# Low parts of the first expert's weights moved from GpSimd to VectorE and behind the tables, maxima scaled inside their reduction, and a new order of the last attention steps

### What does this kernel compute?

```python
scores = scale * q @ k.T + bias          # 4 batches, 8 heads, 768 rows, 64 columns
scores = where(keep, scores, -1e9)
a = exp(scores - max(scores)); a = a / (sum(a) + 1e-9)
x = (a @ v)                              # -> 3072 tokens x 512
logits = x @ w_gate; e = argmax(logits)  # 8 experts
x = gate_w * relu(x @ w1[e]) @ w2[e]     # w1 512 x 1024, w2 1024 x 512
h = x @ w_in                             # 512 x 2048
out = (P(h) / Q(h)) @ w_out              # cubic over quadratic
```

### What was edited?

The low parts of expert 0's first layer (chunks 0 and 1) are computed by VectorE, in eight pieces of 128x512 at the end of eight of its steps. Those of the second layer (chunks 2 and 3) are computed by GpSimd in one operation of 128x2048 each, after the tables are ready and the first tile of tokens is transposed; the loads of expert 1's first two chunks follow them. The reduction for the maxima now scales by -0.125 and takes the minimum, so that the separate scaling goes, and ScalarE waits for each head's own maximum. VectorE normalises a tile one step earlier, the first two queries are turned through another PSUM bank, and the step of tile 22 has an order of its own on three engines.

```diff
@@ GpSimd
-            def low_parts(c, pieces):
+            def low_chunk(c):
                 pool.wait_ge(chunk_in[c % 2], 16 * (c // 2 + 1))
                 pool.wait_ge(hi_in[c], 16)
-                for n in pieces:
-                    at = c * CH + n * CH // 4
-                    ins = pool.tensor_tensor(w_lo[:, at:at + CH // 4], stage[:, c % 2, n * CH // 4:(n + 1) * CH // 4],
-                                             w_hi[:, at:at + CH // 4].bitcast(F32), ALU.subtract)
-                    if n == 3:
-                        ins.then_inc(chunk_ready, 1)
-
-            LOW_AT = {(1, 0): (0, 0), (1, 2): (0, 2), (1, 4): (1, 0), (2, 0): (1, 2), (2, 2): (2, 0), (2, 4): (2, 2), (3, 0): (3, 0),
-                      (3, 2): (3, 2)}
+                pool.tensor_tensor(w_lo[:, c * CH:(c + 1) * CH], stage[:, c % 2, :], w_hi[:, c * CH:(c + 1) * CH].bitcast(F32),
+                                   ALU.subtract).then_inc(chunk_ready, 1)
@@ batch
-                    if (b, i) in LOW_AT:
-                        c, n = LOW_AT[b, i]
-                        low_parts(c, (n, n + 1))
-                        if n == 2 and c < 2:
-                            next_part(c + 2)
+                    if (b, i) in ((1, 4), (3, 0)):
+                        next_part(2 if b == 1 else 3)
@@ after the batches
+            pool.wait_ge(slot_ready, NT // 2)
+            pool.wait_ge(tab_ready, 1)
+            pool.wait_ge(xg_ps, 1)
+            settle(pool)
             for c in range(2):
+                low_chunk(c + 2)
                 pool.wait_ge(chunk_ready, c + 3)
                 fetch(c, expert_src(1)[c], XK[c])
-            pool.wait_ge(slot_ready, NT // 2)
-            pool.wait_ge(xg_ps, 1)
-            settle(pool)
             weight_set(1, 1, expert_src(1), XK, expert_src(2), XK)
@@ ScalarE: evac_q, exps, act_steps
-                src = O_ps if later(b) or i > 0 else X_ps
+                src = O_ps if b * QT + i > 2 else X_ps
-                act.wait_ge(negmax, u + 1)
                 for m in heads:
                     c = ORDER[m]
+                    act.wait_ge(maxed, 4 * u + m + 1)
                     act.activation(prob[:, u % 3, m, 0:w], prob[:, u % 3, m, 0:w], ACT.Exp,
-                                   bias=nm[:, u % 3, m:m + 1], scale=0.125,
+                                   bias=nm[:, u % 3, m:m + 1], scale=-1.0,
+                    if row == LAST - 1:
+                        exps(2 * prev + 1, (0, 1, 2))
+                        evac_o(*divmod(row, QT))
+                        exps(2 * prev + 1, (3,))
+                        evac_pt(2 * prev)
+                        evac_logits(*divmod(row, QT))
+                        evac_pt(2 * prev + 1)
+                        continue
@@ TensorE: turn_query, weigh, logits_of, pe_steps
-                if t > 0:
+                if t > 2:
                     pe.wait_ge(kt_sb, t + 1)
-                turn_into(O_ps if t > 0 else X_ps, "q", *divmod(t, QT))
+                elif t > 0:
+                    pe.wait_ge(qt_sb, t)
+                turn_into(O_ps if t > 2 else X_ps, "q", *divmod(t, QT))
+                    if row == LAST - 1:
+                        turn_probs(2 * prev)
+                        logits_of(*divmod(row, QT))
+                        turn_probs(2 * prev + 1)
+                        pe.wait_ge(lt_sb, row + 1)
+                        route_rank(*divmod(pair, QT // 2))
+                        turn_logits(*divmod(row, QT))
+                        weigh(2 * prev)
+                        weigh(2 * prev + 1)
+                        turn_x(*divmod(row, QT), n=pair)
+                        continue
@@ VectorE: maxes
-                                             tab[:, half * 4 + c, 0:w], 1.0, -3e38, ALU.add, ALU.max,
-                                             mx[:, u % 3, m:m + 1]).then_inc(maxed, 1)
-                if heads[-1] < 3:
-                    return
-                dve.wait_ge(maxed, 4 * u + 4)
-                dve.tensor_scalar(nm[:, u % 3, :], mx[:, u % 3, :], -0.125, None, ALU.mult).then_inc(negmax, 1)
+                                             tab[:, half * 4 + c, 0:w], -0.125, 3e38, ALU.add, ALU.min,
+                                             nm[:, u % 3, m:m + 1]).then_inc(maxed, 1)
@@ VectorE: steps
+            def low_part(c, n):
+                if n == 0:
+                    dve.wait_ge(chunk_in[c % 2], 16 * (c // 2 + 1))
+                    dve.wait_ge(hi_in[c], 16)
+                at = c * CH + n * CH // 4
+                ins = dve.tensor_tensor(w_lo[:, at:at + CH // 4], stage[:, c % 2, n * CH // 4:(n + 1) * CH // 4],
+                                        w_hi[:, at:at + CH // 4].bitcast(F32), ALU.subtract)
+                if n == 3:
+                    ins.then_inc(chunk_ready, 1)
+
+            LOW_AT = [8, 10, 11, 12, 14, 16, 18, 20]
...
-                    if old is not None and old < LAST - 1:
-                        normalise(*divmod(old, QT))
+                    if row == LAST - 1:
+                        evac_pt(2 * prev)
+                        invert(*divmod(prev, QT))
+                        evac_pt(2 * prev + 1)
+                        weigh_logits(*divmod(row, QT))
+                        read_ranks(*divmod(placed, QT // 2))
+                        sum_logits(*divmod(row, QT))
+                        place_pair(*divmod(placed, QT // 2), placed % 2, 1 - placed % 2)
+                        normalise(*divmod(row, QT), XL_ps[row])
+                        continue
...
+                    if row is not None and row < LAST:
+                        normalise(*divmod(row, QT))
                     if placed is not None:
                         place_pair(*divmod(placed, QT // 2), placed % 2, 1 - placed % 2)
                     if picked is not None:
                         pick(*divmod(picked, QT // 2), picked % 2)
-                    if row == LAST - 1:
-                        normalise(*divmod(row, QT), XL_ps[row])
+                    if t in LOW_AT:
+                        low_part(*divmod(LOW_AT.index(t), 4))
```

More of the change, by code:

```diff
@@ L1014, in weigh @@
                         pe.wait_ge(ot_sb, t)
-                    if t + 2 < NT:
+                    if t == 0:
+                        pe.wait_ge(kt_sb, 3)
+                    elif t + 2 < NT:
                         pe.wait_ge(qt_sb, t + 3)
@@ L1059, in logits_of @@
                     pe.wait_ge(x_ready, b * QT + i)
+                else:
+                    pe.wait_ge(qt_sb, 3)
                 for j in range(KB):
@@ L1528, in dve_steps @@
                 for t in STEPS:
-                    now, prev, row, old = tile_at(t), tile_at(t - 1), tile_at(t - 2), tile_at(t - 3)
+                    now, prev, row = tile_at(t), tile_at(t - 1), tile_at(t - 2)
                     placed, picked = rank_at(t), pick_at(t)
-                    if old is not None and old < LAST - 1:
-                        normalise(*divmod(old, QT))
+                    if row == LAST - 1:
[8 more added lines that the diff above has]
+                        continue
                     if now is not None:
@@ L1699, in _ @@
                     dve_full(b)
+                    for n in range(4 if 4 * b < len(LOW_AT) else 0):
+                        low_part(b, n)
                 expert_tables()
```

### Where does the old version spend its time?

The page is one execution under the profiler, slowest core; times in us unless marked ns, Lnnn a source line. Parts: engine busy times, 40 slices in busy tenths (PEclk is TensorE's granted clock), DMA queues, the critical chain, the costliest instruction groups (busy, mean ns, idle before and its releaser), DMA issues.

```text
span 1115.3 us, 19597 instructions
## 1 busy us (share of the span) xinstructions
PE 1072.6 (96%) x5911; PEld 886.0 (79%) x5912; DVE 930.7 (83%) x1825; ACT 592.5 (53%) x1063; POOL 279.0 (25%) x207
## 2 busy tenths in 40 slices
PE   6999889799999999999999999999999999999997
PEld 5887767578888888888878888888888888888885
DVE  6888988759999999999959979977986986987975
ACT  6987777323233232323257656556655665655663
POOL 1122231336756666564300002002001001000101
PEclk9999999999999999999999999999999999999999
DMA  9998960169878978886530010010011002000000
GB/s 201 288 280 194 256 192 21 60 204 301 289 233 278 305 242 274 275 285 232 181 112 23 1 39 38 1 39 38 0 35 42 0 0 74 2 0 10 29 1 38
DMA packets 155755, 142.53 MB, mean 128 GB/s; under 512 B 106160, under 2 KB 122032, under 8 KB 154672
## 3 DMA queue, kind: packets, MB, share of 16 engines
q0 software_dynamic: 27584, 92.48, 24.1%
q1 hardware_dynamic: 127824, 49.19, 17.4%
q10 hardware_dynamic: 288, 0.13, 0.0%
HBM read 118.70 MB, written 23.32 MB: 127 GB/s over the span
## 4 chain that ended last, share of the span: by engine, by line
PE 70%; DVE 8%; ACT 1%; DMA 1%; issue 1%; POOL 0%; POOLq 0%; ACTq 0%; DVEq 0%
PE bank L1196 23%; PE bank L1197 23%; PE bank L1198 23%; DVE bank L1705 1%; DVE poly L1811 1%; DVE poly L1809 1%; PE bank L1268 1%; DVE poly L1824 1%; DVE gl L1833 1%; DVE quot_a L1803 0%; DMA routed_x<-xt,slot_now 0%; DVE quot_a L1827 0%; DVE quot_a L1818 0%; DVE w_lo L1779 0%; DVE quot_b L1827 0%
## 5 line engine op out<-in xcount | busy, mean ns | idle before, releaser
L1705 DVE STREAM_TRANSPOSE bank<-hbuf 32x256 f32<-32x256 f32 x464 | 211.5, 456 | 27.1 <-ACT hbuf L781 20.2
L479 POOL TENSOR_TENSOR w_lo<-stage,w_hi 128x2048 fp32r<-128x2048 f32 x32 | 147.6, 4612 | 69.0 <-DMA w_hi<-in_moe_w_dram 34.0
L630 POOL DMA_INDIRECT out_dram<-stage,ids x24 | 28.5, 1189 | 511.2 <-ACT stage L895 494.3
L1196 PE MATMUL bank<-w_hi,gh 128*128 128x512 f32 x384 | 150.5, 392 | 0.3 <-DVE gl L1833 0.3
L1196 PE MATMUL bank<-x2Th,w_hi 128*128 128x512 f32 x384 | 149.5, 389 | 0.5 <-DVE poly L1811 0.5
L1198 PE MATMUL bank<-w_hi,gl 128*128 128x512 f32 x384 | 149.5, 389 | 0.0
L1197 PE MATMUL bank<-w_lo,gh 128*128 128x512 f32 x384 | 149.5, 389 | 0.0
L1198 PE MATMUL bank<-x2Th,w_lo 128*128 128x512 f32 x384 | 149.4, 389 | 0.0
L1197 PE MATMUL bank<-x2Tl,w_hi 128*128 128x512 f32 x384 | 149.4, 389 | 0.0
L674 ACT ACTIVATE prob<-prob,nm 128x256 f32<-128x256 f32 (+1 forms) x192 | 91.7, 482 | 13.0 <-DVE nm L1429 13.0
L1196 PE MATMUL bank<-w_hi,xTh 128*128 (+1 forms) x240 | 94.2, 393 | 0.3 <-DVE xTl L1619 0.3
(11 more groups left out here) (227 smaller groups left out, 2254.5 us busy)
## 6 DMA issues: line engine op xcount, KB each, us to landing
w_hi<-in_moe_w_dram POOLq DMA_DIRECT2D x32, 1024.0 KB, 7.4
stage<-in_moe_w_dram POOLq DMA_DIRECT2D x32, 1024.0 KB, 8.1
routed_y<-ybuf SPq DMA_DIRECT2D x31, 256.0 KB, 3.8
xg<-routed_x SPq DMA_DIRECT2D x122, 64.0 KB, 4.6
x<-routed_y SPq DMA_DIRECT2D x6, 1056.0 KB, 5.2
kraw<-in_k_dram SPq DMA_DIRECT2D x24, 256.0 KB, 4.1
qraw<-in_q_dram SPq DMA_DIRECT2D x24, 256.0 KB, 4.7
vraw<-in_v_dram SPq DMA_DIRECT2D x24, 256.0 KB, 3.8
```

The lines of the kernel that those rows point to most:

```text
L479: pool.tensor_tensor(w_lo[:, at:at + CH], stage[:, c % 2, :], w_hi[:, at:at + CH].bitcast(F32), ALU.subtract).then_inc(chunk_ready, 1)
L630: pool.indirect_dma_start(out=out[:, :], out_offset=bass.IndirectOffsetOnAxis(ap=ids[:, 0, j:j + 1], axis=0), in_=obuf[:, j // 2, (j % 2) ...
L1196: pe.matmul(dst, lhs_hi, rhs_hi, start=first, stop=False)
L1705: ins = dve.transpose(HB_ps[q // 2][r * QD:(r + 1) * QD, :, q % 2 * QD:(q % 2 + 1) * QD], rows)
```

### How long did it take before?

| | |
|---|---|
| median of 3 runs | 1115.54 us (1114.48 to 1119.09) |
| profiled execution | 1116.85 us, span 1115.3 us |
| TensorE matmul busy | 1072.6 us, 96% of the span |
| VectorE busy | 930.7 us, 83% |
| ScalarE busy | 592.5 us, 53% |
| GpSimd busy | 279.0 us, 25% |
| 20 to 60 us: TensorE, VectorE, ScalarE busy | 39.38, 32.97, 36.51 us of 40 |
| 60 to 100 us | 37.63, 34.88, 33.68 us of 40 |
| 100 to 140 us | 35.60, 34.56, 31.88 us of 40 |
| 195 to 205 us | 6.00, 9.48, 6.14 us of 10 |
| last routing DMA of the attention stage | starts at 219.47 us |
| first product of the expert stage | starts at 229.67 us |

### What did the forecast say?

In the attention stage TensorE is busy over 90% of the time, so only its waits can be taken away. Sum: 1115.5 - 13.0 - 1.7 + 1.5 - 2 - 1 + 1 = 1100.3 us; predicted 1100 us, between 1093 and 1108.

### Faster or slower?

The kernel now needs 1.7% less time.

| | before | after |
|---|---|---|
| median | 1115.92 us (1114.48 to 1119.09, 4 runs) | 1097.67 us (1096.46 to 1099.63, 4 runs) |
| ratio, 95% interval | | 0.9834 (0.9808 to 0.986) |
| span of the profiled execution | 1115.3 us | 1096.5 us |
| VectorE / TensorE busy | 930.7 / 1072.6 us | 915.3 / 1069.3 us |
| first product of the first up stage | 229.67 us | 207.49 us |

The kernel is 18.3 us faster. The last three rows are starts in the trace and tell where: the expert stage starts 22.2 us earlier (229.67 - 207.49), and 3.3 us of that are given back before the third up stage, where the distance from the first product grows from 18.90 to 22.23 us. What is left, 18.85 us, is the whole difference of the spans. Nothing further back contributes.

A forecast was written before the change was run, and what follows sets the result against it.

The forecast's parts named there:

- The eight stalls: Attention stage: GpSimd's low parts hold seven scalings and the pick's small product; removing them saves 13.0 us plus 1.7 us.
- Subtractions on VectorE: Attention stage: eight 128x512 subtractions, 0.69 us each, 5.5 us in all, of which 1.5 us show as loss.
- Scaling and exponentials: Attention stage: separate scaling goes (8.2 us), exponentials start after their own maximum; mostly off the path, 2 us gained.
- The order of the last step: End of the attention stage: the own order of the last steps gains 1 us.
- Late weights of expert 1: Start of the expert stage: expert 1's loads start 8 us later, mostly covered by expert 0's tiles; 1 us lost.
- strongest adverse case: Expert stage start: held small operations and late weights cost 9.2 + 8 us against 15 gained, 1118 us; slower given 0.04.

### Why was the prediction right, and what it left out?

The forecast was 1100 us (1093 to 1108) and faster; measured were 1097.67 us. The main cause of the gain is the one it named: GpSimd's subtractions in the attention steps held VectorE's small operations, and TensorE, busy for 164.23 of the 180 us from 20 to 200 us, waited behind VectorE. With the low parts moved off GpSimd's attention steps alone, everything else as before, the kernel took 1101.95 us against 1114.92 us, 13.0 of the 18.3 us.

That the number came within 3 us is in part luck, for two terms were off in opposite directions. The expert stage starts 22.2 us earlier, where the terms of the forecast for the attention stage add up to 16.2 us; and 3.3 us were lost again at the start of the expert stage, where it charged 1 us, for another reason.

- **The eight stalls, 14.7 us in the sum.** Read from scalings of the maxima that took 2.6 to 3.2 us and elsewhere 0.17 us. Seven of them were priced at 1.85 us each, the length of TensorE's own wait, and 1.7 us were put down to the last, in the choice of each token's expert. The mechanism is confirmed: in the changed kernel no product of TensorE waits for VectorE's copy but for 0.4 us in all, and from 100 to 140 us it is busy for 39.56 us instead of 35.60 us. The price was too low. With the low parts moved alone the stretch that holds the seven is 17.5 us shorter (93.37 instead of 110.86 us), 2.5 us each, and the expert stage starts 18.4 us earlier. ScalarE's exponentials had waited for the held scaling too, 10.7 us in six waits; that this is the difference wasn't tested.
- **Subtractions on VectorE, 1.5 us charged.** With each of them done twice, 5.5 us more work, the kernel took 1097.83 us against 1097.67 us. A second set costs nothing, so the first very likely costs nothing either.
- **Scaling and exponentials, 2 us.** 2.3 us by undoing them in the changed kernel (1099.95 us), which is not clear of noise; 3.7 us alone on the kernel before. In that one the stall did not leave with the scaling but moved to the next small operation (0.17 to 2.95 us).
- **The order of the last step, 1 us.** 2.0 us in the changed kernel (1099.66 us without it), not clear of noise either, and nothing on the kernel before (1114.95 us), where an operation right behind it was still held.
- **Late weights of expert 1, 1 us charged.** They came about 5 us later against the start of the stage and TensorE never waited for them. The loss at this place came another way. GpSimd's second subtraction held VectorE's maximum of two coefficients for 5.01 us, VectorE then stood idle for 3.02 us that the trace does not explain, the low parts of the hidden rows came late, TensorE idled for 2.58 us and started again at half its clock. With the coefficients done during attention instead, the kernel took 1092.65 us, 5.0 us less; the traces put 4.4 us of it down to this wait and the clock behind it. By an estimate from the rows the hold alone, without the idle 3.02 us, would hardly have made TensorE wait. The forecast had the hold of small operations here only in its strongest adverse case and at 0 us in its sum.
- **Normalising a step earlier: not in the sum at all.** Alone, on the kernel before, it brought 9.2 us (1106.57 us), half of the whole gain, though it saves no work: the scatter, and the GpSimd subtraction queued behind it, start earlier against VectorE's step, and five of eight land beside operations that read PSUM and a reduction, which are not held. In the changed kernel it brings nothing (1097.64 us without it). With the low parts put back the loss was 4.8 us, with both undone 13.1 us (1110.77 us). So the gains of the parts alone, 13.0, 9.2, 3.7 and 0.0 us, add up to 25.9 us where 18.3 us were measured. The low parts' move and the earlier normalising remove the same stalls.

What stays open: the 3.02 us between VectorE's last coefficient and its next work, for which the trace shows no cause. VectorE leaves a branch there, and the same 3.01 to 3.26 us stand at this place in seven kernels; with the coefficients moved, its idle time of 4.33 us ends with ScalarE's high parts instead. No run took this idle time away by itself, so how the loss divides between it and the hold isn't shown. How much of the gain is due to the other PSUM bank for the first two queries was not measured either.

### What carries over to other kernels?

When an operation of a few elements on VectorE takes microseconds, look at what GpSimd runs in that moment, and sort VectorE's operations by kind and by where their operands lie. Here additions, scalings, comparisons and maxima between SBUF and SBUF were held until GpSimd's subtraction was through. Operations that read PSUM passed (0.69 us for a copy of 128x512 beside a subtraction as without), and so did reductions from SBUF to SBUF (0.17 and 0.27 us). There are two cures, and they are not additive: move GpSimd's work, or shift its start by a microsecond or two so that it falls beside work that passes. And where such GpSimd work is moved to a new place, take every small operation off VectorE's queue there that is not needed at once: four coefficient operations done earlier were worth 5.0 us of 1097.67. Price a stall by the stretch that gets shorter and not by one engine's wait line: 2.5 against 1.85 us here.

### What was not expected of the hardware?

- By the trace's rows a hold can begin before GpSimd's subtraction does. In the kernel before, a scaling starts at 126.96 us and ends at 130.17 us; GpSimd's row starts at 127.64 us (2.50 us), and from 126.62 us for 0.99 us GpSimd issues a scatter. A scatter alone holds little: with the low parts moved alone, the scaling at 93.93 us takes 0.17 us beside a scatter that runs from 93.42 us for 0.96 us, but the operation on the sums right behind it, at 94.00 us, takes 0.35 instead of 0.16 us and ends 0.03 us before the scatter does. So the scatter may account for the first 0.6 us of the long holds; no run separates the two.
- Two GpSimd subtractions queued back to back hold VectorE as one (3.08 us for two of 1.25 us); VectorE does not get in between them.
- A memset of 128x2560 holds a VectorE operation with one SBUF input as well as a subtraction does (2.3 to 2.9 us beside 2.25 us), and cost the kernel 12.7 us (1114.65 against 1101.95 us), though only seven of the eight held VectorE.
- Scaling and taking a minimum in the reduction cost nothing: 0.42 us for 128x256 with the factor 1.0 and the maximum, 0.42 us with -0.125 and the minimum.
